# Attention feeding two expert layers: another order in the first two steps and at the seam, and the keys loaded before the query copies

**Trace summary.** How to read it: one execution, slowest core, us unless ns; L and a number is a source line. 1 busy time by engine, 2 the same in 40 slices (tenths; PEclk the granted TensorE clock), 3 DMA queues, 4 the chain that set the end, 5 groups by cost and what they waited for, 6 DMA issues and landing times.

```text
span 919.5 us, 17069 instructions
## 1 busy us (share of the span) xinstructions
PE 892.2 (97%) x6276; PEld 711.6 (77%) x6276; DVE 434.6 (47%) x771; ACT 340.5 (37%) x743; POOL 384.9 (42%) x246
## 2 busy tenths in 40 slices
PE   8798999999999999999999999999999999999998
PEld 6466666666668898888888888888888888888886
DVE  5577777777722433232432243335434654444441
ACT  4688888888721111111111111110111443333332
POOL 4688999898347042024006006004657322221200
PEclk9999999999999999999999999999999999999999
DMA  8346566564421002002002000000110000000001
GB/s 264 117 143 197 149 193 174 179 186 137 127 84 48 21 1 69 0 1 69 1 1 70 1 1 29 17 0 27 64 46 0 1 35 13 22 23 23 23 23 47
DMA packets 35253, 60.33 MB, mean 66 GB/s; under 512 B 8464, under 2 KB 18192, under 8 KB 35216
## 3 DMA queue, kind: packets, MB, share of 16 engines
q1 hardware_dynamic: 33776, 59.00, 20.7%
q10 hardware_dynamic: 1440, 0.82, 0.3%
HBM read 44.80 MB, written 5.37 MB: 55 GB/s over the span
## 4 chain that ended last, share of the span: by engine, by line
PE 80%; POOL 12%; issue 5%; DVE 1%; DMA 1%; ACT 0%; POOLq 0%; DVEq 0%; SPq 0%; ACTq 0%
PE ps L1219 32%; PE ps L1253 16%; PE ps L1319 11%; PE ps L1291 11%; POOL raw_k L667 3%; PE ps L1200 3%; PE ps L1151 3%; POOL raw_q L667 2%; POOL rot_q L672 2%; POOL q_lo L688 2%; POOL k_lo L688 2%; PE ps L1179 2%; POOL x_lo L709 1%; PE ps L1303 1%; PE ps L1112 1%
## 5 line engine op out<-in xcount | busy, mean ns | idle before, releaser
L1219 PE MATMUL ps<-x_hi,w_hi 128*128 128x512 f32 (+1 forms) x480 | 177.0, 369 | 0.0
L1219 PE MATMUL ps<-x_lo,w_hi 128*128 128x512 f32 (+1 forms) x480 | 176.7, 368 | 0.0
L1219 PE MATMUL ps<-x_hi,w_lo 128*128 128x512 f32 (+1 forms) x480 | 176.6, 368 | 0.0
L1040 DVE TENSOR_TENSOR hid<-ps,sig 128x512 f32<-128x512 f32 (+1 forms) x60 | 38.3, 638 | 241.6 <-PE ps L1219 210.0
L874 ACT ACTIVATE sig<-ps 128x512 f32<-128x512 f32 (+1 forms) x60 | 33.3, 555 | 301.6 <-PE ps L1219 301.6
L737 POOL TENSOR_SCALAR w_hi<-raw_w 128x1024 fp32r<-128x1024 f32 x15 | 41.2, 2772 | 215.5 <-PE ps L1253 215.5
L957 DVE TENSOR_REDUCE nmax<-ps 128x1 f32<-128x576 f32 x144 | 108.6, 755 | 40.8 <-PE ps L1151 40.0
L834 ACT ACTIVATE prob<-ps,nmax 128x576 f32<-128x576 f32 x128 | 94.7, 740 | 23.0 <-DVE nmax L957 19.4
L1219 PEld LDWEIGHTS ps<-x_hi,w_hi 128*128 128x128 f32 x480 | 90.5, 189 | 15.9 <-issue 0.9
L1219 PEld LDWEIGHTS ps<-x_hi,w_lo 128*128 128x128 f32 x480 | 90.5, 189 | 15.1
L1219 PEld LDWEIGHTS ps<-x_lo,w_hi 128*128 128x128 f32 x480 | 90.5, 189 | 14.7
(11 more groups left out here) (115 smaller groups left out, 1627.3 us busy)
## 6 DMA issues: line engine op xcount, KB each, us to landing
raw_q<-in_q SPq DMA_DIRECT2D x15, 640.0 KB, 5.1
raw_k<-in_k SPq DMA_DIRECT2D x15, 640.0 KB, 4.5
q_hi<-q_hi SPq DMA_DIRECT2D x28, 160.0 KB, 2.7
q_lo<-q_lo SPq DMA_DIRECT2D x28, 160.0 KB, 2.8
out_y<-y_sb SPq DMA_DIRECT2D x17, 256.0 KB, 2.0
v_sb<-in_v SPq DMA_DIRECT2D x16, 256.0 KB, 2.5
rrep<-inverses SPq DMA_DIRECT2D x16, 256.0 KB, 3.4
raw_w<-in_moe_w_gate SPq DMA_DIRECT2D x6, 512.0 KB, 3.6
```

The costliest lines, as they stand in the source:

```text
L1219: last = nc.tensor.matmul(in_parts(gv_ps[f][n][:, 0:size(c)], c), w, x, start=m == 0, stop=m == len(todo) - 1)
```

**Old kernel.**

| what | value |
|---|---|
| median of 3 runs | 919.48 us |
| the profiled execution's own time, span | 921.33 us, 919.5 us |
| busy: PE, POOL, DVE, ACT over the span | 892.2, 384.9, 434.6, 340.5 us |
| span up to the loop's steady part (0 to 46.87 us): PE busy | 38.71 us |
| 237 to 268 us, where attention gives over to the expert layer: PE busy | 28.22 us |
| four zero matmuls of the fill in the chain, at 19.15 us | 0.92 us |
| copy of a first weight to its high piece in the chain, at 244.46 us | DVE, 2.06 us |

**Reference program.**

```python
# q, k, v: [4, 8, 576, 64] float32
q_rot, k_rot = rotate(q), rotate(k)            # x * cos + swapped halves * sin, by position
scores = q_rot @ k_rot.T / sqrt(64)
attn = exp(scores - max(scores))
attn = attn / (sum(attn) + 1e-9)
x = (attn @ v) as [2304, 512]
x = (sigmoid(x @ w_gate) * (x @ w_val)) @ w_out        # d_ff 1536: the expert layer
h = x @ w_in                                           # d_ff 1024
solu = h * softmax(h)
out = (solu - mean) / sqrt(var + 1e-6) * g_ln @ w_out2
```

**Patch.** It does six things. In the order of SyncE, LK and LV change places, so that a step now issues LQ, RW, RR, LK, T, LV. The copies T of pairs from 3 on wait for one more signal, the first score tile of the pair before. In step 0 TensorE turns AB1 after S7 and AB0 after S8, and ACT follows. In step 1 TensorE runs PV0 before AB1, ACT makes kh later, and POOL does RK before XL. The zero matmuls go from 17 to 14 rounds (`WARM`) and from 26 to 35 in all (`FILL`). At the seam the first two weights' high pieces are copied behind PV0 and behind AB0y of step 15 and no longer behind S5 and S6, and the gate products 1 and 2 stand behind K and AB2 of step 16 and no longer behind PV0.

```diff
-        ORDER_SP = ["LQ", "RW", "RR", "LV", "T", "LK"]
-        FIRST_PE = ["S0", "S1", "S2", "S3", "S4", "S5", "S6", "AB1", "S7", "AB0", "S8"]
+        ORDER_SP = ["LQ", "RW", "RR", "LK", "T", "LV"]
+        FIRST_PE = ["S0", "S1", "S2", "S3", "S4", "S5", "S6", "S7", "AB1", "S8", "AB0"]
...
-        SECOND_PE = [..., "PV0b", "S5", "S6", "AB1", "PV0", "S7", "AB0", "S8", "PV1"]
-        SECOND_ACT = [..., "Ky", "S1", "kh", "AB2x", "S2", "AB3x", ...]
-        SECOND_POOL = ["ql", "kl", "RQ", "XL", "RK"]
+        SECOND_PE = [..., "PV0b", "S5", "S6", "PV0", "AB1", "S7", "AB0", "S8", "PV1"]
+        SECOND_ACT = [..., "Ky", "S1", "AB2x", "S2", "kh", "AB3x", ...]
+        SECOND_POOL = ["ql", "kl", "RQ", "RK", "XL"]
...
-        WARM = 17
-        FILL = {"S1": 5, "S2": 6, "S3": 1, "S4": 2, "S5": 1, "S6": 4, "S7": 1, "S8": 6}
-        BETWEEN = {"Q": (0,), "PV0": (1, 2), "PV1": (3,)}
+        WARM = 14
+        FILL = {"S1": 5, "S2": 10, "S3": 2, "S4": 4, "S5": 2, "S6": 2, "S7": 2, "S8": 8}
+        BETWEEN = {"Q": (0,), "K": (1,), "AB2": (2,), "PV1": (3,)}
...
                 else:
+                    if not early(p, 3):
+                        hold(sc_full, num(p) * SLOTS - SLOTS + 1)
                     sp.wait_ge(q_lo, num(p) - 1)
...
                 if name[:2] == "PV":
                     normal(int(name[2]), p, step)
+                    if step == PAIRS - 1 and name == "PV0":
+                        first_weights(0)
...
                     maxs(int(name[1:]), p)
-                    if step == PAIRS - 1 and name in ("S5", "S6"):
-                        first_weights(int(name[1:]) - 5)
...
                     turned(name, p, step)
+                    if step == PAIRS - 1 and name == "AB0y":
+                        first_weights(1)
```

More of the change, by code:

```diff
@@ L293, in build @@
         ORDER_POOL = ["ql", "RQ", "kl", "RK", "XL"]
-        ORDER_SP = ["LQ", "RW", "RR", "LV", "T", "LK"]
-        FIRST_PE = ["S0", "S1", "S2", "S3", "S4", "S5", "S6", "AB1", "S7", "AB0", "S8"]
-        FIRST_ACT = ["S0", "qB", "S1", "S2", "S3", "S4", "S5", "S6", "AB1x", "S7", "AB0x", "S8", "AB1y"]
+        ORDER_SP = ["LQ", "RW", "RR", "LK", "T", "LV"]
+        FIRST_PE = ["S0", "S1", "S2", "S3", "S4", "S5", "S6", "S7", "AB1", "S8", "AB0"]
+        FIRST_ACT = ["S0", "qB", "S1", "S2", "S3", "S4", "S5", "S6", "S7", "AB1x", "S8", "AB0x", "AB1y"]
         FIRST_DVE = ["S0", "kB", "qB", "S1", "S2", "S3", "S4", "S5", "S6", "S7", "S8", "AB0y", "INV"]
         FIRST_SP = ["LV", "T"]
-        SECOND_PE = ["Q", "S0", "S1", "K", "AB2", "S2", "PV0a", "S3", "AB3", "S4", "PV0b", "S5", "S6", "AB1", "PV0", "S7", "AB0", "S8", "PV1"]
-        SECOND_ACT = ["qh", "Qx", "Qy", "S0", "Ky", "S1", "kh", "AB2x", "S2", "AB3x", "S3", "S4", "S5", "S6", "AB1x", "S7", "AB0x", "S8", "AB1y"]
-        SECOND_POOL = ["ql", "kl", "RQ", "XL", "RK"]
+        SECOND_PE = ["Q", "S0", "S1", "K", "AB2", "S2", "PV0a", "S3", "AB3", "S4", "PV0b", "S5", "S6", "PV0", "AB1", "S7", "AB0", "S8", "PV1"]
+        SECOND_ACT = ["qh", "Qx", "Qy", "S0", "Ky", "S1", "AB2x", "S2", "kh", "AB3x", "S3", "S4", "S5", "S6", "AB1x", "S7", "AB0x", "S8", "AB1y"]
+        SECOND_POOL = ["ql", "kl", "RQ", "RK", "XL"]
         LAST_PE = ["Q", "K", "AB2", "AB3", "PV0a", "PV0b", "PV0", "PV1"]
```

**Predicted.** In the loop POOL (13.3 us) and TensorE (13.9 us of a 14.69 us step) were taken as almost equally full. Gains of 3.5 us in the loop, 1 us at the seam and 0.5 us in steps 0 and 1 sum to 5 us: 914.5 us (910 to 918.5).

**Effect.** The kernel needs nearly the same time, 0.42% less.

The changed kernel takes 915.25 us (median of 8 runs, 914.78 to 917.17) where the kernel before, on the same chip, takes 919.44 us: a ratio of 0.9958 with a 95% interval of 0.9949 to 0.9967, 4.2 us less by the medians. The profiled execution is the longest of the eight, 917.17 us with a span of 915.4 us.

The account below looks back on a forecast made before the run.

Parts of the forecast that it names:

- GpSimd's wait for the keys: Loop: keys' load issued about 5 us earlier, so POOL's one wait a step, 15.0 us over twelve steps, should go.
- the step that failed: Loop: S0's wait for k_lo, 0.35 us in each of twelve steps (4.2 us; 2.5 us by name), comes back; 3.5 us taken.
- Steps 0 and 1: Nine more zero matmuls (2.1 us, mostly inside waits) and RK before XL in step 1: together 0.5 us gained.
- The seam: Seam to expert layer: PV1's 1.2 us wait for a normalisation behind a 2.06 us DVE weight copy; 1 us comes back.
- The way to the other side: Loop: inverses or query copies land 0.7 us late each step, about 5 us lost, 923 us; chance of slower 0.10.

**Why the prediction had the time right and the place wrong.**

The prediction gave 914.5 us from three gains: 3.5 us in the loop from the keys' load, 1 us at the seam, and 0.5 us in steps 0 and 1. The time came to 915.25 us against 919.44 us, but two of the three terms were off, in opposite directions: the loop was put about 2.5 us or more too high, steps 0 and 1 about 1 us too low. That the sum came near the measured time is luck to that extent.

**The main cause.** Most of the gain is TensorE's own waits in two single steps. With the orders of TensorE and ACT in step 1 and the seam changed, and the loads left alone, the kernel took 0.9969 of the time before (0.9957 to 0.9980), 2.9 us less; the whole change on the same chip took 0.9952 (0.9939 to 0.9966), 4.4 us less. Apart they gave 0.9987 and 0.9985, so they add up within the intervals.

**GpSimd's wait for the keys: right.** It was said that the wait would go because the load no longer stands behind the query copies. It went from 15.0 us to 0.5 us. The load was issued 4.2 us after the write of the inverses and no longer 10.6 us after it, 6.4 us earlier in its step (about 5 us had been said).

**What that is worth: the step that failed.** The prediction took the 0.35 us that TensorE waited for `k_lo` in one step, and 2.5 us over the loop, for a toll of each of twelve steps, and expected 3.5 us, though the row it read counts only five such waits in that stretch. Changing the order of the loads alone gave 0.8 us (ratio 0.9991, 0.9980 to 1.0002, so 1.8 us at most and perhaps nothing), and taking that part out of the whole change left 2.9 us of gain (ratio 0.9968) where the whole had 3.9 us in its own comparison. By the ratios both come to about 1 us, but the first interval does not shut out zero and the intervals of the other two overlap. The twelve loop steps took 173.85 to 176.19 us, 174.8 us in the mean, in eight traces with the old order of the loads, and 173.74, 173.95 and 174.81 us, 174.2 us in the mean, in three with the new: 0.6 us. The toll was not a toll of each step: in eight traces with the old order of the loads TensorE waited for k_lo 2.5, 0.7, 1.5, 1.0, 0.2, 0.2, 1.6 and 0.6 us over the loop, 1.0 us in the mean, and the prediction had read the largest. In three traces with the new order it never did.

The reason is in the kernel before, in numbers that were there to read. GpSimd went round in a lap: low pieces of the queries, copies, keys' load, rotation, XL, and the low pieces again. From 184.65 us to 199.06 us that lap is 14.4 us: 1.6 us for q_lo, 2.5 us for the issue of the copies, 4.3 us for the load up to the rotation, 4.6 us for the rotation, 1.4 us for XL. TensorE's step, when nothing outside holds it, is 14.5 us (173.85 us for twelve steps in the shortest trace with the old order, 173.74 us in the shortest with the new). GpSimd's 14.4 us is one of its shorter laps: over ten of them GpSimd's rotation came round every 14.63 us in this trace (61.28 to 207.59 us), and in the other seven traces with the old order every 14.4 to 14.6 us. So two laps of nearly the same length run side by side, and by this reading the load's is in TensorE's way only when a load lands late. A chain that ran through GpSimd for most of the loop (12% of the span) did not mean that a faster GpSimd makes the loop faster. Freed, it waits for ACT's k_hi, 16.3 us, where it had waited for the keys, 15.0 us.

**What the clock has in it.** Part of the rest goes with the clock and need not be the loads'. The granted clock over the span was 0.998 or more in all 13 runs of the whole change (0.9994 in the mean); in the 150 runs of the kernel before and of its partly changed versions it was below that in 70 (0.9971 in the mean). Among runs of one kernel the time rises by 0.31 us for each thousandth that this clock is lower, so the difference is worth about 0.7 us, an estimate from all 163 runs. With everything changed but the order of the loads, the four runs at 0.998 or more have a median of 915.64 us, 0.2 to 0.4 us above the two medians of the whole change (915.25 and 915.47 us). So beside the other parts the order of the loads may be worth less than 1 us by itself. Why the clock holds in the whole change stays open: neither the part in step 0 alone (0.992 to 1.00), nor the order of the loads alone (0.994 to 1.00), nor all but that order (0.996 to 1.00) does it.

**Steps 0 and 1: size and mechanism missed.** Together they were put at 0.5 us, with RK before XL as what helps in step 1. RK before XL alone gave nothing that can be seen (0.9995, 0.9986 to 1.0004). What helped was passed over: ACT stood 0.85 us before k_hi because the rotated keys were not there, which held the copies of AB2 and with them TensorE's turn of AB3 by 1.09 us; and TensorE stood 1.15 us before the turn of AB1 while PV0, which waited for nothing, was next in line. With the two orders alone step 1 fell from 17.79 to 15.84 us and the kernel by 1.2 us (0.9987, 0.9978 to 0.9996); with kh, ACT's high piece of the keys, moved behind S2 alone step 1 took 16.77 us, so each is about half, if what is left is put down to PV0 ahead of AB1, which was not run alone. The step 0 part alone gave nothing (1.0004, 0.9993 to 1.0015).

**The seam: right.** 1 us was expected from the weight copy of 2 us or more standing ahead of PV0's normalisation on DVE. The wait of 1.24 us at PV1 went, 0.33 us came back as a wait for the inverse sums, and step 15 fell from 15.68 to 14.57 us. Alone the seam gave 1.4 us (0.9985, 0.9976 to 0.9994). From the end of step 15 to the last XL only 0.16 us more came back, where the gates are spread over the turns: they filled waits of 0.56 and 0.70 us, and a new one of 0.95 us came before the last PV1.

**The way to the other side.** Late copies were named as what could turn the gain into a loss. They do land later, 4.5 to 4.8 us after their issue where it was 2.7 to 2.8 us, and once, at 73.64 us, S0 waited 1.18 us for them. But with the new order GpSimd stands 2.9 us further ahead at 180 us (it starts the keys' rotation 2.9 us before the write of the inverses, where it was 0.1 us behind it), so the copies are issued 8.4 and 7.2 us before the S0 that reads them, where it was 6.0 and 4.8 us, and the delay is hidden in all other steps of that trace; in two further traces with the new order TensorE's matmuls never waited for the copies. The Trainium skill, DMA: Bandwidth & Descriptors, section "Issuing engines are not separate DMA queues", says that DMAs started by ScalarE, SyncE or GpSimd all run on the same 16 engines and interleave there. The trace agrees as far as SyncE, which issues all of these, can show it: what was moved into the same stretch slowed down together, the values' load from 2.5 to 4.4 us, and the sum of the bytes was unchanged.

**What to carry to other kernels.**

When two engines each go round in nearly the same time, find the lap of each, loads and their issue included, before pricing a wait of one of them; relieving one is worth at most the difference. A wait read in one trace of a loop is one draw: look whether it comes in every step. In the odd steps at the ends of a pipeline, look for an item that waits while the one behind it is ready; two such swaps in one step gave 1.2 us here (0.4 to 2.0), no less than the change of the loads in twelve steps (0.8 us, -0.2 to 1.8). And before a difference of 1 us is put down to an order, compare the granted clocks of the runs.

**What the runs showed of the hardware.**

The granted clock of TensorE is not the same from one execution to the next. In the kernel with the loads' order alone it was 0.67 in one stretch and 0.50, the lower level of 1.2 GHz, in the next, after a stretch in which TensorE had been busy for 4.00 us of 4 (windows: length, then busy us of PE, PEld, DVE, ACT, POOL, and the clock ahead of the last two):

```profile
8.00:12.00 4.00, 4.00 (x23) 2.64 (x19) 3.43 (x7) 1.48 (x4) 0.00 (x0) 1.00 1.05 398
12.00:16.00 4.00, 2.63 (x12) 1.84 (x10) 2.17 (x4) 2.13 (x6) 3.58 (x3) 0.67 0.47 115
16.00:20.00 4.00, 4.00 (x15) 2.83 (x15) 1.88 (x3) 2.34 (x6) 3.92 (x4) 0.50 1.05 387
```

In step 0 that cost nothing that shows (step 0 ended at 27.77 us, and at 27.47 and 27.81 us in two traces of the same step 0 whose clock stayed at 1.00 there). In step 1 it did: the second profile of the whole change had a clock of 0.72 and 0.85 from 28 to 36 us, after a stretch in which TensorE was busy for 2.07 us of 4, and its step 1 took 17.10 us where the first, at 1.00, had 15.85 us, 1.25 us lost:

```profile
24.00:28.00 4.00, 2.07 (x28) 1.50 (x28) 1.50 (x5) 2.43 (x10) 3.92 (x3) 1.00 0.00 1
28.00:32.00 4.00, 3.72 (x39) 2.33 (x40) 2.48 (x5) 3.70 (x9) 3.92 (x4) 0.72 0.23 65
32.00:36.00 4.00, 3.97 (x32) 2.00 (x32) 2.62 (x5) 2.17 (x6) 4.00 (x4) 0.85 0.87 234
```

The Trainium skill, TensorE: Matmul & The Clock Gate, section "What's actually happening", puts it as "the default state is throttled, and activity releases the throttle". These rows agree in that the clock fell behind or within a stretch in which TensorE idled. But such a stretch alone does not bring it down: in the trace with the seam changed alone TensorE idled as much at the same places and the clock stayed at 1.00.

```profile
12.00:16.00 4.00, 2.11 (x14) 1.28 (x15) 2.62 (x4) 2.82 (x8) 3.85 (x3) 1.00 0.57 147
...
24.00:28.00 4.00, 2.04 (x28) 1.44 (x28) 1.11 (x3) 1.97 (x8) 3.92 (x3) 1.00 0.02 4
28.00:32.00 4.00, 2.76 (x34) 1.60 (x36) 2.76 (x5) 3.17 (x8) 3.92 (x5) 1.00 0.25 70
```

What a fall costs depends on the waits around it: in the trace with RK before XL alone, where TensorE keeps its waits in step 1, a clock of 0.70 and 0.88 from 28 to 36 us left that step at 17.94 us, 0.15 us above the 17.79 us of the kernel before at 1.00. With more zero matmuls in step 0 the clock stayed at 1.00 there in all four traces (12 to 20 us; TensorE was busy for 3.55 to 3.60 us of the first 4 us and not for 2.11 to 2.65 us), where with the old step 0 it did in two of seven. But that didn't settle it for the kernel: the runs with step 0 changed alone had mean clocks from 0.992 to 1.00. And since one draw of the clock is worth 1.25 us, a difference of 1 us between two single traces of this kernel, taken over the whole span, says nothing; step by step, with the clock beside it, it does.
